# Retention and routed experts on one core: gate columns spread on the chip, keys' decay shared with ScalarE, gate products of two tiles moved

**Trace summary.** How to read it: one execution, slowest core, us unless ns; L and a number is a source line. 1 busy time by engine, 2 the same in 40 slices (tenths; PEclk the granted TensorE clock), 3 DMA queues, 4 the chain that set the end, 5 groups by cost and what they waited for, 6 DMA issues and landing times.

```text
span 1032.8 us, 17048 instructions
## 1 busy us (share of the span) xinstructions
PE 1005.2 (97%) x6145; PEld 902.7 (87%) x6145; DVE 731.1 (71%) x2509; ACT 517.3 (50%) x1052; POOL 159.3 (15%) x146
## 2 busy tenths in 40 slices
PE   8999888899999999999999999999999999999997
PEld 7999844788889889988998889988998999989996
DVE  2899978887788778877887788778877643454321
ACT  1466555435463546354635463546354645453543
POOL 3799901100010002000200010001000110011001
PEclk9999989999999999999999999999999999999999
DMA  9888624510142014201430133013401350033000
GB/s 353 299 285 278 230 88 143 194 42 1 64 147 76 1 62 133 92 1 62 123 102 1 62 115 110 1 62 95 131 1 62 98 161 28 1 112 114 1 1 31
DMA packets 30276, 102.31 MB, mean 99 GB/s; under 512 B 3952, under 2 KB 4080, under 8 KB 30064
## 3 DMA queue, kind: packets, MB, share of 16 engines
q1 hardware_dynamic: 26352, 88.63, 26.0%
q0 software_dynamic: 3840, 12.59, 3.7%
HBM read 88.62 MB, written 12.58 MB: 98 GB/s over the span
## 4 chain that ended last, share of the span: by engine, by line
PE 83%; POOL 7%; DVE 5%; DMA 2%; issue 2%; ACT 1%; SPq 0%; POOLq 0%; DVEq 0%
PE psum L726 26%; PE psum L728 25%; PE psum L727 25%; POOL product L1294 4%; POOL kdec L1284 1%; POOL qdec L1280 1%; PE psum L588 1%; PE psum L719 1%; DMA rows_io<-x_rows,tok 1%; PE psum L657 1%; DMA gate_rows<-gate 1%; PE psum L646 1%; PE psum L574 1%; DVE hits L1014 1%; PE psum L604 1%
## 5 line engine op out<-in xcount | busy, mean ns | idle before, releaser
L1226 DVE SCALAR_TENSOR_TENSOR soft<-psum,soft 128x384 f32<-128x384 f32 x128 | 71.2, 556 | 129.1 <-ACT soft L907 128.6
L726 PE MATMUL psum<-mT_hi,kept 128*128 128x384 f32 x416 | 145.5, 350 | 0.0
L728 PE MATMUL psum<-mT_hi,kept 128*128 128x384 f32 x416 | 140.1, 337 | 0.0
L727 PE MATMUL psum<-mT_lo,kept 128*128 128x384 f32 x416 | 139.9, 336 | 0.0
L903 ACT ACTIVATE soft<-psum 128x384 f32<-128x384 f32 x128 | 63.0, 492 | 132.9 <-PE psum L728 132.9
L728 PE MATMUL psum<-kept,a_lo 128*128 128x512 f32 x312 | 123.6, 396 | 0.0
L727 PE MATMUL psum<-kept,a_hi 128*128 128x512 f32 x312 | 123.1, 394 | 0.0
L726 PE MATMUL psum<-kept,a_hi 128*128 128x512 f32 x312 | 122.0, 391 | 0.0
L1307 POOL DMA_INDIRECT rows_io<-x_rows,tok x24 | 25.2, 1051 | 577.0 <-DVE tok L1192 572.1
L913 ACT CAST a_hi<-soft 128x384 fp32r<-128x384 f32 x128 | 65.7, 513 | 92.8 <-DVE soft L1226 92.8
L726 PE MATMUL psum<-xT_hi,wa_hi 128*128 128x384 f32 x256 | 89.7, 350 | 0.4 <-DVE xT_lo L1199 0.4
(11 more groups left out here) (159 smaller groups left out, 2271.3 us busy)
## 6 DMA issues: line engine op xcount, KB each, us to landing
w_raw<-w_expert SPq DMA_DIRECT2D x64, 512.0 KB, 3.6
chunk<-qkv SPq DMA_DIRECT2D x48, 512.0 KB, 6.1
w_raw<-w_mlp SPq DMA_DIRECT2D x37, 512.0 KB, 3.5
x_rows<-row SPq DMA_DIRECT2D x24, 256.0 KB, 2.9
gate_cols<-gate_c SPq DMA_DIRECT2D x1, 2048.0 KB, 16.9
qtab<-c_qtab SPq DMA_DIRECT2D x5, 256.0 KB, 10.0
mask<-c_mask SPq DMA_DIRECT2D x1, 512.0 KB, 5.5
rows_io<-x_rows,tok POOLq DMA_INDIRECT x24, 3.5
```

The source lines that it names most:

```text
L726: e.matmul(o, lh, rh, start=start, stop=False, skip_group_check=True)
L727: e.matmul(o, lh, rl, start=False, stop=False, skip_group_check=True)
L728: return e.matmul(o, ll, rh, start=False, stop=stop, skip_group_check=True)
L1226: e.scalar_tensor_tensor(out=q, in0=psum[:, work_bank(("step", s)), 0:CAP], scalar=0.0, in1=q, op0=ALU.max, op1=ALU.add).then_inc(soft_don ...
```

**Starting point.**

| what | value |
|---|---|
| time, median of 3 | 1034.71 us (1033.7 to 1035.13) |
| the profiled execution's own time | 1034.78 us |
| its span | 1032.8 us |
| busy over the span | PE 1005.2 us (97%), DVE 731.1 us (71%), ACT 517.3 us (50%), POOL 159.3 us (15%) |
| granted TensorE clock, mean | 0.988 |
| GpSimd (POOL) on the chain of waits | 7% of the span |

**Reference program.**

```python
for t in range(S):
    state = gamma[None, :, None, None] * state + np.einsum('bhd,bhe->bhde', k[:, :, t], v[:, :, t])
    y[:, :, t] = scale * np.einsum('bhd,bhde->bhe', q[:, :, t], state)
...
logits = x @ w_gate
order = np.argsort(-logits.flatten())
...
h = np.maximum(x[mask] @ w1[e], 0.0)
out[mask] = h @ w2[e]
...
h = x @ w_in
g = np.maximum(h, 0.0) + np.log1p(np.exp(-np.abs(h)))
return g @ w_out
```

**Modification.** The gate columns, before an 8-fold load broadcast to all partitions (2048 KB), are loaded as 8 rows in three places, cut into three bf16 parts, and spread to 128 partitions by eight TensorE matmuls with a selecting matrix; ScalarE and VectorE copy four results each from PSUM. The tables for the decayed queries of chunks 2 to 5 are made on ScalarE from that of the chunk before, where they were loaded. ScalarE makes the decayed keys of heads 4 to 7, GpSimd those of heads 0 to 3. The gate products of tiles 0 and 1 are made on VectorE and GpSimd as those of other tiles; GpSimd takes three of eight products in chunks 0, 2 and 4 (before: 0 and 5). Loads are reordered, some issues wait for earlier loads to land, and the last tile's turned row is copied ahead of ScalarE's sums of tile 22.

```diff
@@ -45,7 +45,10 @@
     ktab = gamma[:, None] ** -np.arange(S, dtype=np.float64)
     ktab = ktab.reshape(H, n_chunk, P).transpose(2, 1, 0)
     n_tile = B * n_chunk
+    per_chunk = np.repeat(gamma ** P, Dh).reshape(n_pair, 2 * Dh).T
     small = {
+        "per_chunk": per_chunk,
+        "spread": (i[:, None] % 64 == np.arange(E)).astype(float) + (i[:, None] == 96 + np.arange(E)),
         "ident": np.eye(P),
         "before": (i[:, None] < i[None, :]).astype(float),
         "lane": np.broadcast_to(i + 1.0, (P, P)),
@@ -167,13 +170,16 @@
         RING = 4
         X_RING = 3
         assert X_RING == RING - 1
-        GATE_ON_PE = (0, 1, NT - 1)
-        ld_mask = sem("ld_mask")
+        GATE_ON_PE = (NT - 1,)
+        KEY_ACT = 4
+        ld_mask = [sem(f"ld_mask{i}") for i in range(2)]
+        ld_ktab = sem("ld_ktab")
         ld_const = sem("ld_const")
+        ld_rows = sem("ld_rows")
         ld_gate = sem("ld_gate")
-        ld_qtab = [sem(f"ld_qtab{c}") for c in range(NCH)]
+        ld_qtab = sem("ld_qtab")
         ld_qk = [sem(f"ld_qk{i}") for i in range(RING)]
         ld_kv = [sem(f"ld_kv{i}") for i in range(RING)]
         st_rows = [sem(f"st_rows{i}") for i in range(3)]
@@ -183,9 +189,17 @@
 
 
         ones_set = sem("ones_set")
+        raw_clear = sem("raw_clear")
+        pick_made = sem("pick_made")
+        part_made = sem("part_made")
+        gate_spread = sem("gate_spread")
+        gate_by_act = sem("gate_by_act")
+        gate_by_dve = sem("gate_by_dve")
         tabs_set = sem("tabs_set")
         state_clear = sem("state_clear")
+        qtab_made = sem("qtab_made")
         decayed = sem("decayed")
+        keys_by_act = sem("keys_by_act")
         scored = sem("scored")
         masked = sem("masked")
         y_ready = sem("y_ready")
@@ -247,6 +261,8 @@
 
         small = sbuf(ctx, "small", [P, c_small.shape[1]])
         ident = small[:, at["ident"][0]:at["ident"][1]]
+        spread = small[:, at["spread"][0]:at["spread"][1]]
+        per_chunk = small[:, at["per_chunk"][0]:at["per_chunk"][1]]
         prefer = small[:, at["prefer"][0]:at["prefer"][1]]
         steps = small[:, at["steps"][0]:at["steps"][1]]
         where = small[:, at["where"][0]:at["where"][1]].rearrange("p (t v) -> p t v", v=2)
@@ -271,6 +287,10 @@
         row = sbuf(attn, "row", [P, 3, D])
         unused = sbuf(attn, "unused", [P, 2, D])
         product = sbuf(attn, "product", [P, 2, D])
+        gate_raw, gate_rest = unused[:, 0], unused[:, 1]
+        gate_parts = sbuf(attn, "gate_parts", [P, D], BF16)
+        gate_pick = sbuf(attn, "gate_pick", [P, E, P], BF16)
         attn.close()
 
         masked_l = sbuf(ctx, "masked_l", [P, E, NT])
@@ -346,7 +366,7 @@
             return sum(1 if m % NCH in (0, NCH - 1) else 2 for m in range(n + 1))
 
         def pool_experts(n):
-            return 3 if n % NCH in (0, NCH - 1) else 2
+            return 3 if n % NCH in (0, 2, 4) else 2
 
         def dve_dots_upto(n):
             return sum(E - pool_experts(m) for m in range(n + 1) if m not in GATE_ON_PE)
@@ -497,21 +517,26 @@
                     chunk_read(w, n - RING)
                 e.dma_start(chunk[:, n % RING, CH // 2:CH], qkv[n, :, CH // 2:CH]).then_inc(ld_kv[n % RING], 16)
 
-            def load_qtab(c):
-                e.dma_start(qtab[:, c], c_qtab.rearrange("p (c a b) -> p c a b", c=NCH, a=NPAIR)[:, c]).then_inc(ld_qtab[c], 16)
 
             load_qk(0)
-            e.dma_start(mask[:], c_mask.rearrange("p (a b) -> p a b", a=2)).then_inc(ld_mask, 16)
+            w.wait_ge(raw_clear, 1)
+            for at_row in (0, 64, 96):
+                e.dma_start(gate_raw[at_row:at_row + E, :], gate_c.rearrange("(e d) -> e d", e=E)).then_inc(ld_gate, 16)
+            e.dma_start(small[:], c_small).then_inc(ld_const, 16)
+            for half in range(2):
+                e.dma_start(mask[:, half], c_mask.rearrange("p (a b) -> p a b", a=2)[:, half]).then_inc(ld_mask[half], 16)
+            load_kv(0)
+            e.dma_start(ktab[:], c_ktab.rearrange("p (a b) -> p a b", a=NCH)).then_inc(ld_ktab, 16)
             load_qk(1)
-            load_kv(0)
-            e.dma_start(ktab[:], c_ktab.rearrange("p (a b) -> p a b", a=NCH)).then_inc(ld_const, 16)
-            e.dma_start(small[:], c_small).then_inc(ld_const, 16)
-            e.dma_start(gate_rows[:], gate).then_inc(ld_const, 16)
-            load_qtab(1)
+            w.wait_ge(ld_mask[1], 16)
+            e.dma_start(qtab[:, 1], c_qtab.rearrange("p (c a b) -> p c a b", c=NCH, a=NPAIR)[:, 1]).then_inc(ld_qtab, 16)
+            e.dma_start(gate_rows[:], gate).then_inc(ld_rows, 16)
             load_kv(1)
+            w.wait_ge(ld_kv[0], 16)
             load_qk(2)
-            load_qtab(2)
+            w.wait_ge(ld_qk[1], 16)
             load_kv(2)
+            w.wait_ge(ld_kv[1], 16)
             def load_raw(n, src):
                 e.dma_start(w_raw[:, n % X_RING, :], src).then_inc(ld_raw[n % X_RING], 16)
 
@@ -523,12 +548,8 @@
                 if n + RING - 1 < NT:
                     load_qk(n + RING - 1)
                     load_kv(n + RING - 1)
-                    if n + RING - 1 < NCH:
-                        load_qtab(n + RING - 1)
                 elif n < NT:
                     load_raw(n - (NT - RING + 1), w_mlp[FM - 1 - (n - (NT - RING + 1))])
-                if n == 0:
-                    e.dma_start(gate_cols[:].rearrange("p e d -> p (e d)"), gate_c.partition_broadcast(P)).then_inc(ld_gate, 16)
             for n in range(RING - 1, KEPT):
                 w.wait_ge(kept_summed, 2 * (n - X_RING + 1))
                 load_raw(n, w_mlp[FM - 1 - n])
@@ -581,6 +602,10 @@
                 y_bank = Y_BANKS[n % 3]
                 w.wait_ge(masked, 2 * (n + 1))
                 w.wait_ge(ld_kv[n % RING], 16 * (n // RING + 1))
+                if n == 1:
+                    w.wait_ge(gate_by_act, E // 2)
+                if n == 2:
+                    w.wait_ge(gate_by_dve, E // 2)
                 if n >= 3:
                     w.wait_ge(row_out, n - 2)
                     logits_read(w, n - 3)
@@ -597,6 +622,7 @@
                 mm.then_inc(y_ready, 1)
                 if c < NCH - 1:
                     w.wait_ge(decayed, decays_upto(n))
+                    w.wait_ge(keys_by_act, (H - KEY_ACT) * states_upto(n))
                     if n > 0:
                         w.wait_ge(state_kept, 2 * states_upto(n - 1))
                     for a in range(NPAIR):
@@ -608,7 +634,7 @@
             def gate_turn(n):
                 bank = Y_BANKS[n % 3]
                 w.wait_ge(row_out, n + 1)
-                w.wait_ge(ld_const, 48)
+                w.wait_ge(ld_const, 16)
                 for k in range(KD):
                     mm = e.transpose(psum[:, bank, k * P:(k + 1) * P], row[:, n % 3, k * P:(k + 1) * P], ident)
                 mm.then_inc(row_turned, 1)
@@ -616,18 +642,33 @@
             def gate_product(n):
                 bank = Y_BANKS[n % 3]
                 w.wait_ge(rowT_kept, gates_upto(n))
+                w.wait_ge(ld_rows, 16)
                 for k in range(KD):
                     mm = e.matmul(psum[:, bank, 0:E], rowT[:, n % 2, k, :], gate_rows[:, k, :], start=k == 0, stop=k == KD - 1)
                 mm.then_inc(gate_summed, 1)
+            def spread_gate(x):
+                w.wait_ge(pick_made, 1)
+                w.wait_ge(part_made, 5)
+                if x >= 2:
+                    w.wait_ge((gate_by_act, gate_by_dve)[x % 2], x // 2)
+                e.matmul(psum[:, Y_BANKS[1 + x % 2], :], gate_pick[:, x, :], gate_parts[:], start=True, stop=True).then_inc(gate_spread, 1)
 
             keep_busy(30, Y_BANKS[2])
             for n in range(NT + 3):
                 if n < NT:
                     scores(n)
                     if n < 2:
-                        keep_busy(20, Y_BANKS[2])
+                        keep_busy(10, Y_BANKS[2])
+                    if n == 2:
+                        for x in range(E // 2, E):
+                            spread_gate(x)
                 if 1 <= n <= NT:
                     outputs(n - 1)
+                    if n == 1:
+                        for x in range(E // 2):
+                            spread_gate(x)
                 if n - 3 in GATE_ON_PE:
                     gate_product(n - 3)
                 if n - 2 in GATE_ON_PE:
@@ -841,10 +882,52 @@
                 w.wait_ge(kept_summed, m + 1)
                 e.copy(kept_half(m)[2], psum[:, kept_bank(m), :]).then_inc(kept_split, 1)
 
-            dots = 0
+            def next_table(c):
+                if c == 2:
+                    w.wait_ge(ld_qtab, 16)
+                    w.wait_ge(ld_const, 16)
+                else:
+                    w.wait_ge(qtab_made, NPAIR * (c - 2))
+                for a in range(NPAIR):
+                    e.activation(qtab[:, c, a, :], qtab[:, c - 1, a, :], ACT.Copy,
+                                 scale=per_chunk[:, a:a + 1]).then_inc(qtab_made, 1)
+            made_dots = [0]
```

(82 more changed lines are left out.)

**After the run.** Run time stayed within half a per cent, up by 0.44%.

The changed kernel took 1039.5 us (median of 7 runs, 1037.26 to 1040.63) against 1034.71 us (7 runs, 1032.79 to 1038.99): a ratio of 1.0044, with a 95% interval of 1.0028 to 1.006. It is slower by 0.44%, where 0.7% less was forecast. The profiled execution took 1038.15 us, with a span of 1036.4 us.

What follows compares the result with a forecast made beforehand. GpSimd was taken to set the end of the first 132 us, with VectorE also without slack. Start unchanged, then 3, 3 and 1 us less, summed to minus 7 us: 1027.8 us, range 1022.5 to 1033.5.

Steps and rivals of the forecast that it cites:

- I leave these near 18.5 us: Start: outputs of tile 1 stay near 18.5 us, the earlier mask set against the spread and its eight evictions.
- the earlier first mask: Start: the first mask no longer waits for the gate rows that land at 11.24 us; no separate size given.
- Some 3 us less from there to GpSimd's decayed keys of tile 7: After tile 1's outputs: without TensorE's turns and products of tiles 0 and 1, GpSimd reaches these keys 3 us sooner.
- About 3 us less in the steady part: Last 18 tiles: GpSimd sheds half its decays, gains a product; 0.6 to 1.3 us saved per six tiles.
- One us less in the tail: Tail: the last tile's turned row is copied ahead of the last dots, saving 1 us.
- The way to the other side: Tile loop: ScalarE's four decays delay state and row 0.5 us in 23 tiles, 11.5 us, 1039 us; slower: chance 0.09.

Runs made afterwards that it cites:

- steady part of the change alone: Kernel before the change, plus only half the keys' decay on ScalarE and three GpSimd products in chunks 0, 2 and 4: 1033.83 us against 1034.83, ratio 0.9992.

**Why the prediction was wrong.**

The main cause of the slower time is the start: TensorE began the outputs of tile 1 (the second tile of 128 tokens) at 25.83 us in place of 18.42, 7.4 us later, and behind them a loop in which TensorE, VectorE and GpSimd are all nearly full (busy for 20.0, 19.5 and 20.0 of the 20 us from 60 to 80 us) has no room to catch up: where a run won 4.7 us at that point, 4.9 us of them were there at the end of the stage. The gains behind it, 4.0 us in the steady part, could not pay for it. The 7.4 us have two parts, and each was taken away by a run of its own.

- **The spread in the way, about 4 us.** Eight matmuls that spread the gate columns over the partitions, each pair waiting for copies of the pair before out of the same two PSUM banks, stood between state sum of tile 0 and outputs of tile 1, and ScalarE's copies began only behind those of state and row of tile 0: 5.8 us where it had been 1.7. With the same matmuls and copies moved ahead of tile 1's scores, in part into a time in which TensorE waited for a load, the outputs of tile 1 started 4.7 us earlier and the kernel took 1033.7 us, no measurable difference from the kernel before the change (ratio 0.9988, 0.9971 to 1.0005).
- **A late load and half the clock, about 3.3 us.** In the new order the queries and keys of tile 1 landed at 11.5 us, and TensorE, which takes their scores ahead of tile 0's outputs, stood idle for 3.7 us. The granted clock fell to 0.50, 1.2 GHz, until past 20 us, so that outputs and state sum of tile 0 took 5.4 us; at 1.00 they took 2.9 us. The Trainium skill, "TensorE: Matmul & The Clock Gate", Part 1, says that the array's clock is throttled by default and activity releases it, with two levels, 1.2 and 2.4 GHz; the trace agrees: the same eight state matmuls took 2.02 us at 0.50 and 1.06 us at 1.00. With 60 dummy matmuls (their results are not used) in the gap in place of 10, the clock stayed at 1.00, tile 1's outputs started 4.4 us earlier, and the kernel took 1035.7 us (1.0016, 0.9998 to 1.0033). With the loads of tile 1 earlier, those outputs started 3.6 us earlier, and it took 1035.4 us (1.0007, 0.9985 to 1.0029).

The run with the spread moved and the run with the gap filled each win more than their part of the 7.4 us, since the kernel before itself lost time to the clock there: its outputs and state sum of tile 0 took 3.9 us, where 2.9 is possible, and the scores behind them 1.8, where 1.2 is. The two gains lie in different places. With the spread moved, the state sum of tile 0 ended at 20.1 us, as late as in the changed kernel, and all was won behind it; with the gap filled, it ended at 15.6 us, and the spread behind it took its 5.8 us as before. Both together were not tried.

Point by point:

- *"I leave these near 18.5 us"*, said of the outputs of tile 1, is the step that failed. The prediction named the spread and its eight evictions ahead of them, but set their cost off against the earlier first mask (the decay mask on the scores of tile 0) without adding up either; they started at 25.83 us. The mask did come earlier, ending at 10.03 us, but the outputs of tile 0 behind it started at 14.60 us in place of 12.87, because of the load; the clock was not thought of at all.
- *Some 3 us less from there to GpSimd's decayed keys of tile 7* was wrong in sign: it took 1.4 us more (28.25 against 26.81 us), and 28.3 us also with the spread moved or the gap filled, so this term is one of its own. GpSimd's third product of tile 0 needs a buffer that ScalarE frees only behind the rows of tile 1, its part of the keys' decay of tile 2 and a table (2.1 us for these two), and waited 5.08 us for it. With two products for that tile in place of three the kernel took 1037.1 us, 2.4 less between the medians (the intervals of the two ratios just overlap), and in the traces the logits were there 1.7 us earlier. Taking the gate products that tiles 0 and 1 brought to the two engines back to TensorE did not help: 1041.0 us (ratio 1.0065, 1.0041 to 1.0088), no less than the changed kernel.
- *About 3 us less in the steady part* was right in mechanism and a little small: 4.0 us (74.91 against 78.89 us from the keys of tile 7 to the products of tile 21). GpSimd's part of a keys' decay holds it for 0.57 us where all of it took 1.00, so that half the work saved 0.43 us and not 0.50; the stretch has 14 such decays, 6.0 us, and two products more, 2.5 us, which makes 3.5 of the 4.0 us, an estimate from these rows. With the steady part of the change alone, the same stretch took 74.65 us.
- *One us less in the tail* came out as 0.7 us more. Tile 22 now has a third product on GpSimd, which waited for ScalarE behind the copy of the turned row and ended at 136.0 us; the logits of tile 23 were copied behind ScalarE's next casts.
- *The way to the other side*, ScalarE's decays holding up its copies, is not how it came about: ScalarE still idles 10.8 of 65 us waiting for GpSimd's products, and the steady part alone was not slower (1033.8 against 1034.8 us, ratio 0.9992, 0.9975 to 1.0009). That this rival named 1039 us, and 1039.5 was measured, is chance.

The sum that was forecast, 0 - 3 - 3 - 1 = -7 us, measured +7.4 + 1.4 - 4.0 + 0.7, or +5.6 us before rounding, at the logits of the profiled executions, and +4.8 us between the medians.

**What to carry to other kernels.**

Add up the fill of a pipeline as carefully as its steady state: work that is cheap in sum (eight matmuls and eight copies) costs its whole chain when it stands between the first two tiles (5.8 us here, where 1.0 is possible), and in this kernel started the next outputs 4.7 us earlier when it stood where TensorE had to wait anyway. After any new order of loads, look at what the engine that runs in program order needs first, and at the granted clock behind the gap. A buffer pair shared with another engine makes a third item wait for that engine's place in its own order, so a share that is right in the steady state can stall at either end.

**What the runs showed of the hardware.**

An idle gap of TensorE at the start cost more than its length: behind 3.7 us without a matmul the clock was 0.50 from 11 to past 20 us; with the gap filled to 0.5 us it stayed at 1.00. In the kernel before, behind a gap of 2.54 us, it was 0.58 on the mean from 14 to 18 us. In a profiled execution of the kernel with earlier loads, one further gap of 1.49 us near 49 us, waiting for a load, was followed by 0.50 from 52 us until past 58. The length of the gap alone does not tell: with the steady part of the change alone, a gap of 1.44 us, until 13.19 us, was followed by 1.00 until 20 us.

Some of VectorE's casts from SBUF to SBUF stretched while GpSimd was working: a 64x512 cast to bf16 took 1.14 us beside a GpSimd cast that ran from 5.96 to 7.24 us. In the kernel with the loads of tile 1 earlier, where that GpSimd cast began only at 12.44 us, the same VectorE cast took 0.42 us. A 128x128 cast took 1.30 us beside a GpSimd product; in the kernel before it took 0.22 us, although a GpSimd decay had begun 0.02 us ahead of it, so not every one is stretched. VectorE's timeline of the changed kernel shows both casts and, between them and beside GpSimd's products of 26.29 to 28.79 us, two masks that read PSUM and are not stretched (1.28 us for two, 682 ns each on the mean later on):

```profile
6.39 1.14 DVE L1035 CAST gate_parts<-unused 64x512 bf16<-64x512 f32 x1
...
26.04 1.28 DVE L1050 TENSOR_TENSOR score<-psum,mask 128x512 f32<-128x512 f32 x2
...
27.57 1.30 DVE L1059 CAST lane<-small 128x128 bf16<-128x128 f32 x1
```

The Trainium skill, "GPSIMD Engine Reference", Specifications, says that GpSimd shares its SBUF interfaces with VectorE and that certain VectorE instructions contend for them; the rows of the two long casts agree. What the stretched casts cost the kernel was not measured alone.
